# Order of the last gate-unit loads and the first tile's work in an attention, soft-MoE and top-1 MoE kernel

**Trace summary.** One profiled execution on the slowest core, in us unless ns is written; L12 is line 12 of the kernel. 1 busy time (PEld: TensorE's weight loads), 2 busy tenths in 40 slices (PEclk: granted clock), 3 DMA queues, 4 the chain that ended last, 5 costly groups with the idle time before them and its releaser, 6 DMA issues.

```text
span 422.9 us, 10028 instructions
## 1 busy us (share of the span) xinstructions
PE 391.4 (93%) x3632; PEld 302.7 (72%) x3633; DVE 260.9 (62%) x485; ACT 137.4 (32%) x307; POOL 148.6 (35%) x169
## 2 busy tenths in 40 slices
PE   7879997699888967999999999999999999999994
PEld 6668785573326534778888888888888888888883
DVE  1579998750102880796786667756686567866630
ACT  4789997331002100322222221322222221322220
POOL 3255542404000005023553346433553355433221
PEclk9999999999999988999999999999999999999999
DMA  8989996999999999767777511100111011111110
GB/s 276 362 289 394 390 272 200 392 361 428 431 425 428 423 431 389 272 223 235 251 266 230 201 53 51 51 28 28 53 50 45 10 53 51 50 30 28 53 52 6
DMA packets 31954, 87.32 MB, mean 206 GB/s; under 512 B 6252, under 2 KB 15020, under 8 KB 29868
## 3 DMA queue, kind: packets, MB, share of 16 engines
q1 hardware_dynamic: 27740, 76.66, 49.3%
q0 software_dynamic: 4032, 9.55, 6.9%
q10 hardware_dynamic: 144, 0.59, 0.3%
HBM read 77.27 MB, written 10.04 MB: 206 GB/s over the span
## 4 chain that ended last, share of the span: by engine, by line
PE 74%; DMA 14%; DVE 4%; issue 4%; ACT 3%; SPq 1%; POOL 0%; DVEq 0%; POOLq 0%
PE bank L953 49%; DMA arena<-in_moe_w 12%; PE hid L947 4%; PE hid L841 3%; PE hid L628 2%; DMA arena<-in_x 2%; PE bank L859 2%; PE bank L658 2%; PE bank L652 1%; PE bank L694 1%; PE bank L672 1%; PE hid L641 1%; ACT arena L1033 1%; PE bank L787 1%; PE bank L679 1%
## 5 line engine op out<-in xcount | busy, mean ns | idle before, releaser
L562 POOL DMA_INDIRECT out<-z,rows_to x36 | 50.1, 1392 | 120.7 <-DVE z L1505 87.6
L953 PE MATMUL bank<-parts,z 128*128 128x256 f32 x360 | 82.1, 379 | 0.0
L1155 ACT ACTIVATE z<-bank 128x256 f32<-128x256 f32 x72 | 27.7, 385 | 143.3 <-PE bank L953 143.3
L953 PEld LDWEIGHTS bank<-parts,z 128*128 128x128 f32 x360 | 67.1, 190 | 8.4
L953 PE MATMUL bank<-arena,extra 128*128 x288 | 65.3, 380 | 0.5 <-DVE z L1505 0.5
L953 PEld LDWEIGHTS bank<-arena,extra 128*128 128x128 f32 x288 | 53.8, 190 | 9.1 <-issue 1.2
L1505 DVE TENSOR_TENSOR z<-z,bank 128x256 f32<-128x256 f32 x72 | 30.0, 418 | 46.0 <-ACT z L1155 29.1
L953 PE MATMUL bank<-parts,extra 128*128 128x256 f32 x216 | 51.0, 379 | 0.0
L535 POOL DMA_INDIRECT z<-token_rows,rows_from x32 | 40.7, 1271 | 18.8 <-POOL rows_from L542 12.5
L953 PEld LDWEIGHTS bank<-parts,extra 128*128 128x128 f32 x216 | 41.0, 190 | 5.6
L953 PE MATMUL bank<-arena,z 128*128 x144 | 35.8, 391 | 0.0
(11 more groups left out here) (233 smaller groups left out, 541.5 us busy)
## 6 DMA issues: line engine op xcount, KB each, us to landing
arena<-in_moe_w SPq DMA_DIRECT2D x17, 2048.0 KB, 13.5
arena<-in_moe_w SPq DMA_DIRECT2D x28, 512.0 KB, 8.6
parts<-in_moe_w SPq DMA_DIRECT2D x5, 2048.0 KB, 14.0
arena<-in_x SPq DMA_DIRECT2D x6, 1024.0 KB, 8.4
extra<-in_moe_w SPq DMA_DIRECT2D x4, 512.0 KB, 11.6
arena<-in_moe_w SPq DMA_DIRECT2D x2, 1024.0 KB, 12.6
parts<-in_moe_w SPq DMA_DIRECT2D x1, 1536.0 KB, 11.4
arena<-in_x SPq DMA_DIRECT2D x2, 512.0 KB, 5.2
```

What stands on the lines that cost most here:

```text
L562: e.indirect_dma_start(out, bass.IndirectOffsetOnAxis(ap=rows_to[:, 2 * q + d:2 * q + d + 1], axis=0), ysb[q][d], None, bounds_check=last_ ...
L953: mm = e.matmul(to, left[:, c, :], right(c), start=(c == 0 and not add), stop=(c == 3), skip_group_check=True)
L1155: e.activation((y11, y12, y22, y21)[k], z_out[1 - q], ACT.Copy).then_inc(copies, 1)
```

**Timings so far.**

| What | Value |
|---|---|
| median time of three runs | 422.59 us |
| profiled execution, its own time | 424.97 us |
| its span in the trace | 422.9 us |
| TensorE busy | 391.4 us (93%) |
| VectorE busy | 260.9 us (62%) |
| ScalarE busy | 137.4 us (32%) |
| DMA rate, 86 to 113 us | 403 GB/s, 0.98 of the engines' time |
| DMA rate, 113 to 128 us | 428 GB/s, 1.01 |
| DMA rate, 164 to 168 us | 372 GB/s, 1.02 |
| DMA rate, 176 to 187 us | 212 GB/s, 0.59 |
| granted TensorE clock, 160 to 164 / 164 to 168 / 168 to 172 us | 0.85 / 0.72 / 1.00 |

**Reference program.**

```
scores  = x @ state.T / 8            # 8 batches, 8 heads, 512 tokens, 32 states, 64 wide
xread   = softmax(scores) @ state;  sread = softmax(scores.T) @ x
X       = concat(xread, sread)       # 4352 rows of 512
logits  = X @ phi                    # 8 experts x 4 slots
slots   = softmax(logits, over rows).T @ X
so[e]   = relu(slots[e] @ w1[e]) @ w2[e]         # 512 x 1024, 1024 x 512
Y       = softmax(logits, over slots) @ so
lg      = Y @ w_gate; e_idx = argmax(lg)          # 8 experts
h       = relu(Y[mask] @ v1[e]); out[mask] = gate * eom * (h @ v2[e])
```

**Modification.** Six gate units are loaded in fixed order. The seventh loaded is now that of expert 6, or of expert 7 if the first tile is expert 7's; two new entries (`late`) name the experts of the last two units. Then v2 of the first tile's expert is loaded into slot 0 as soon as the fifth unit's products are made there, and only then the eighth gate unit. The eighth unit's products (`hidden_weights(NE - 1)`) are made inside the first tile, after its fifth product, and the hidden layer of the second tile follows after the sixth product. ScalarE keeps a copy of the slot outputs (`soL`) for that. In the routing, the row code is multiplied into the tile one-hots by GpSimd (`tile_row`) and no longer into the lane one-hots by VectorE, and the sort comes after the fourth gate unit and no longer after the fifth. At the end of the attention the logits of the state reads are made ahead of those of the last batch's rows. Slots of the last units are shifted to match.

```diff
-SLOT = [0, 1, 2, 5, 10, 7, 4, 6] + [3, 9, 8, 0, 1, 2, 5, 4] + [7, 6, 3, 9, 8, 0, 9, 8]
+SLOT = [0, 1, 2, 5, 10, 7, 4, 6] + [3, 9, 8, 0, 1, 2, 5, 4] + [6, 3, 9, 8, 0, 7, 9, 6]
...
 # SyncE
-            for u in range(11, NU - 1):
+            for u in range(11, NU - 2):
                 load_w(u)
-            load_last()
-            wait_used(e, NU - 3)
-            e.wait_ge(sidx_ready, 1)
-            e.wait_ge(order_ready, 1)
+            e.wait_ge(order_ready, 2)
+            def load_late(i):
+                u = NU - 2 + i
+                wait_used(e, last_user(u))
+                ex = e.value_load(late[0:1, i:i + 1], min_val=NE - 2, max_val=NE - 1)
+                e.dma_start(slot(SLOT[u]), v1[bass.ds(ex, 1), :, :].rearrange("o (p c) n -> p (o c n)", p=P))\
+                 .then_inc(w_in[SLOT[u]], 16)
+            load_late(0)
+            e.wait_ge(order_ready, 3)
+            wait_used(e, last_user_of(0))
             for i in range(NE):
+                if i == 1:
+                    load_late(1)
+                    wait_used(e, NU - 3)
+                    e.wait_ge(sidx_ready, 1)
+                if i == SLOT[NU - 1]:
+                    wait_used(e, NU - 1)
                 ex = e.value_load(order[0:1, i:i + 1], min_val=0, max_val=NE - 1)
...
 # TensorE, end of the attention
+                if k == STEPS - 1:
+                    read_logits()
                 if last:
                     logits_across(k - 3)
-                if k == STEPS - 1:
-                    read_logits()
...
 # TensorE, gate units
-            for ex in range(NE):
-                if ex == NE - 1:
-                    keep_clock(16, pL)
+            for ex in range(NE - 1):
                 hidden_weights(ex)
...
 # TensorE, a tile
                 product(z_b, s3[q], made(t3[q]), add=True)
-                with live_tile(e, live, t + 1):
-                    if exists(t + 1):
-                        hidden(t + 1, 1 - q)
+                first = isinstance(t, int) and t == 0
+                if first:
+                    hidden_weights(NE - 1)
+                else:
+                    with live_tile(e, live, t + 1):
+                        if exists(t + 1):
+                            hidden(t + 1, 1 - q)
...
                 product(z_a, s4[q], kept(1, 1))
+                if first:
+                    hidden(1, 1)
...
+            keep_clock(12, pL)
             turn_c(0, 0)
...
 # VectorE, first tile
+                if isinstance(t, int) and t == 0:
+                    e.wait_ge(g_kept, NE)
+                    weights_now(1, 1)
...
-                e.tensor_scalar(lane_row[:, t, :], lane[:, :], dlane[:, t:t + 1], code_f[:, t:t + 1], ALU.is_equal, ALU.mult)\
+                e.tensor_scalar(lane_hot[:, t, :], lane[:, :], dlane[:, t:t + 1], None, ALU.is_equal)\
...
-SORT_AFTER = 4
+SORT_AFTER = 3
```

More of the change, by code:

```diff
@@ L62, in last_user, with last_user_of @@
     return before[-1] if before else None
+def last_user_of(s):
+    return [u for u in range(NU) if SLOT[u] == s][-1]
 def build(nc, x, state, phi, w1, w2, wgate, wogate, v1, v2, out, table):
@@ L112, in build @@
         gNow = [z1[:, NE * GW + GW * q:NE * GW + GW * (q + 1)] for q in range(2)]
-        lane_row = slot(LANES)[:, 0:NT * P // 2].bitcast(BF16).rearrange("p (t l) -> p t l", t=NT)
-        tile_hot = slot(LANES)[:, 2176:2176 + NT * ST].bitcast(BF16).rearrange("p (t s) -> p t s", t=NT)
+        lane_hot = slot(LANES)[:, 0:NT * P // 2].bitcast(BF16).rearrange("p (t l) -> p t l", t=NT)
+        tile_hot, tile_row = [slot(LANES)[:, 2176 + 832 * i:2176 + 832 * i + NT * ST].bitcast(BF16)
+                              .rearrange("p (t s) -> p t s", t=NT) for i in range(2)]
         z2 = sb("z2", [P, 2560])
@@ L142, in build @@
         lgT = sb("lgT", [P, P])
+        soL = z3[:, 3072:3072 + CD * NS].rearrange("p (c s) -> p c s", c=CD)
         cT = extra[:, CD * P:CD * P + TS]
@@ L177, in build @@
         tpos = sb("tpos", [1, ST], I32)
+        swap, late = sb("swap", [1, 1]), sb("late", [1, 2], I32)
         up8, turned8, texpf = sb("up8", [1, NE]), sb("turned8", [1, NE], I32), sb("texpf", [1, ST])
@@ L209, in build @@
         w_in, w_used = [sem(f"w_in{q}") for q in range(NE + 3)], sem("w_used")
-        last_in, v2_half = sem("last_in"), sem("v2_half")
+        v2_half = sem("v2_half")
         v2_in, v2_ready = [sem(f"v2_in{q}") for q in range(NE)], sem("v2_ready")
@@ L379, in load_w @@
                     e.dma_start(slot(SLOT[u])[:, a:a + step], rows[:, a:a + step]).then_inc(w_in[SLOT[u]], 16)
[L381 to L387, removed]
             for b in range(1, 5):
@@ L526, in _ @@
             e.memset(hTm, 0.0).then_inc(ht_zero, 1)
+            e.wait_ge(id_ready, 2)
+            e.wait_ge(tiles_ready, 1)
+            e.tensor_tensor(tile_row, tile_hot, code[:, :].bitcast(F32).unsqueeze(2).to_broadcast([P, NT, 2 * ST]),
+                            ALU.mult).then_inc(tiles_ready, 1)
             e.wait_ge(sidx_ready, 1)
@@ L888, in hidden_weights @@
                     e.wait_ge(g_kept, ex - 3)
+                if ex == NE - 1:
+                    e.wait_ge(sot_ready, 2)
+                left = soL if ex == NE - 1 else soT
                 w = slot(SLOT[u]).rearrange("p (c n) -> p c n", c=CD)
                 for c in range(CD):
-                    if ex == NE - 1 and c == CD - 1:
-                        e.wait_ge(last_in, 16)
                     for q in range(4):
-                        mm = e.matmul(pG[ex % 4][32 * q:32 * q + 32, 0:GW], soT[:, c, 0:NS],
+                        mm = e.matmul(pG[ex % 4][32 * q:32 * q + 32, 0:GW], left[:, c, 0:NS],
                                       w[:, c, GW * q:GW * q + GW], start=(c == 0), stop=(c == CD - 1))
@@ L908, in sort_rows @@
             def sort_rows():
-                e.wait_ge(tiles_ready, 1)
+                e.wait_ge(tiles_ready, 2)
                 for t in range(NT):
                     e.wait_ge(lane_ready, t + 1)
-                    mm = e.matmul(pT[:, 0:2 * ST], lane_row[:, t, :], tile_hot[:, t, :], start=(t == 0), stop=(t == NT - 1))
+                    mm = e.matmul(pT[:, 0:2 * ST], lane_hot[:, t, :], tile_row[:, t, :], start=(t == 0), stop=(t == NT - 1))
                 mm.then_inc(sort_psum, 1)
             e.wait_ge(l2_copied, 2)
-            for ex in range(NE):
-                if ex == NE - 1:
-                    keep_clock(16, pL)
+            for ex in range(NE - 1):
                 hidden_weights(ex)
@@ L1013, in _, with keep_reads @@
                              ACT.Copy, scale=SCALE).then_inc(pre_copied, 1)
+            def keep_reads(q):
+                e.wait_ge(srt_psum, q + 1)
+                e.activation(srT[:, q, :, :].rearrange("p g (b n) -> p b g n", b=4),
+                             pX[q][:, :].rearrange("p (b g n) -> p b g n", b=4, g=G), ACT.Copy).then_inc(srt_copied, 1)
             def exp_tokens(b, i):
@@ L1040, in _ @@
                                      ACT.Copy, scale=1.0 / SCALE).then_inc(pre_copied, 1)
+                if k == STEPS - 1:
+                    keep_reads(1)
                 if 0 <= k - 3 < NB:
@@ L1070, in _ @@
                         e.activation(sT[i], pS[i][:, :], ACT.Copy).then_inc(st_copied, 1)
[L1071 to L1077, removed]
+                if k == NB:
+                    keep_reads(0)
                 if k == STEPS - 1:
@@ L1133, in _ @@
             e.dma_start(table[FIRST_ROW:TABLE, :].rearrange("(p t) w -> p (t w)", p=P), z2[:, 0:NT * ROWW]).then_inc(table_out, 16)
-            for ex in range(2, NE):
+            e.wait_ge(sot_ready, 1)
+            e.activation(soL[:, :, :], soT[:, :, 0:NS], ACT.Copy).then_inc(sot_ready, 1)
+            for ex in range(2, NE - 1):
                 keep_g(ex)
@@ L1163, in step @@
                 copy_out(t, q, 2)
+                if isinstance(t, int) and t == 0:
+                    keep_g(NE - 1)
                 with live_tile(e, live, t + 1):
@@ L1336, in _ @@
             e.wait_ge(l2_copied, 2)
-            code_f = code[:, :].bitcast(F32)
             lgate, lout = l2[:, :, 0:NE], l2[:, :, NE:2 * NE]
@@ L1409, in _ @@
             e.wait_ge(texp_step, 2)
-            e.tensor_scalar(texp[:, 0:ST], texpf[:, :], float(NE - 1), None, ALU.min).then_inc(texp_ready, 1)
+            e.tensor_scalar(swap[:, :], texpf[:, 0:1], float(2 - NE), 0.0, ALU.add, ALU.max).then_inc(texp_step, 1)
+            e.wait_ge(texp_step, 3)
+            e.tensor_scalar(texp[:, 0:ST], texpf[:, :], float(NE - 1), swap[:, 0:1], ALU.min, ALU.subtract)\
+             .then_inc(texp_ready, 1)
+            e.tensor_scalar(late[:, 0:1], swap[:, :], float(NE - 2), None, ALU.add).then_inc(order_ready, 1)
+            e.tensor_scalar(late[:, 1:2], swap[:, :], -1.0, float(NE - 1), ALU.mult, ALU.add).then_inc(order_ready, 1)
             e.tensor_scalar(tpos[:, :], texpf[:, :], float(NE - 1), texpf[:, 0:1], ALU.min, ALU.subtract).then_inc(texp_ready, 1)
@@ L1414, in _ @@
```

(7 more changed lines are left out.)

**Effect.** Run time went up by 0.58%.

The changed kernel takes 426.85 us (median of nine runs, 424.49 to 428.92) where the kernel before took 424.85 us beside it (nine runs): a ratio of 1.0058, 95% interval 1.003 to 1.0086. It is slower, by 2.0 us in the medians, where about 1 us less was forecast. The profiled execution took 426.85 us, with a span of 424.8 us.

A forecast was written before the change was run, and what follows sets the result against it. The prediction took full DMA queues to bound the kernel from 86 to 176 us, and TensorE from 187.23. Its terms, 3.2 - 2.6 + 0.5, made about 1 us faster: 421.5 us, 8 times in 10 between 418.5 and 424.

The forecast's parts named there:

- the part forecast as a gain of 0.5 us: End of the attention: state reads put first shorten the stretch before 86 us by perhaps 0.9 us; queues may pass on half.
- The earlier start of the first tile: Before the first tile: with its second-layer load ahead of the eighth gate unit, it starts at 169.7 instead of 172.94, gaining 3.2 us.
- the seventh unit's products: On TensorE before the first tile: they still end at 164.24 us.
- the twelve transpositions that keep the clock up: On TensorE before the first tile: they take 2.2 us, by the sixteen that took 2.96 us.
- The longer first tile: In the first tile: it grows from 14.3 to about 16.9 us, giving 2.6 back of the 3.2 gained.
- The added products: In the first tile: the eighth unit's products, which stood in a DMA wait, now take 1.98 us there.
- The stall: After the second tile's hidden layer: one product covers 1.9 of the output sum's 3.0 us, a 1.1 us stall, against 0.45 before.
- The late load: Strongest slower way: sort holds the fifth unit's products, slot 0 comes free late, first load starts after queue ran dry: 424.5 us.
- The shorter routing: In the routing before the first tile: it is shorter and hides behind the loads, with no term in the sum.

**Why the prediction was wrong.**

The forecast was about 1 us faster, 421.5 us, in a range of 418.5 to 424; the kernel came out 0.58% slower (0.30 to 0.86%), 426.85 us beside 424.85.

**The main cause** is the part forecast as a gain of 0.5 us: making the logits of the state reads ahead of those of the last batch's rows. Put alone into the kernel before, it costs 0.33% (0.11 to 0.54%), 1.4 us, by the middle figures over half of the loss. When it is taken out of the changed kernel, the ratio falls from 1.0058 to 1.0021 (0.9991 to 1.005), which agrees but by itself isn't clear of noise. The forecast took it that TensorE would be done sooner, and let the queues pass on half of 0.9 us. What it missed is in the timeline of the kernel before, which had 0.85 us of TensorE standing still in the middle of the reads, put down to "issue". In all eight kernels traced (before, changed and six variants) that stop comes behind the same 44th product after the last turn of attention weights, and TensorE goes on 2.8 to 3.6 us after that turn. In the old order the row logits are made before it; in the new they fall behind it. The first w2 load waits for the row logits, since they free its slot: its issue ends 3.9 to 5.3 us after the turn in the five kernels with the reads first, and 2.3 us in the three without. The next loads come late too, and in four of the five traces TensorE's granted clock falls to 0.50 behind the stop. So the load queues move 260 to 371 GB/s in the 18 us from the turn on, and 376 to 393 in the old order. The loads are the limit up to the gate units, so the first gate-unit product comes 59.8 to 63.2 us after the turn and not 58.1 to 58.4. How the cost divides between the late first load, the stop, the clock and ScalarE's copy of the reads, which moves ahead with them, wasn't run.

**The earlier start of the first tile**, forecast as 3.2 us, came out in its size: counted from the first gate-unit product, the first tile's first product comes 34.13 us after it and not 37.34, 3.21 us sooner. But that was partly luck. The forecast let the seventh unit's products end where they had ended, held by that unit's arrival. In the trace the products of the fifth to seventh units stand behind the sort, up to 167.62 us, 29.96 us after the first gate-unit product and not 28.64. From there to the first tile the forecast had 5.5 us, and it took 4.17: the twelve transpositions that keep the clock up took 1.53 us and not 2.2, and the stretch from the turn of the combine weights to the tile 2.88 and not 3.3. The two errors, 1.3 us each, cancel. And the sums of the tile have a limit of their own: in VectorE's program both first tiles' combine weights come before them, and the last gather for those lands at 171.02 us.

**The longer first tile**, forecast as 2.6 us, is 3.56 us (14.29 to 17.85), so it gives the start back and 0.35 us more. The added products were sized right, 1.93 us. The stall was not: the next tile waits 1.44 us for VectorE's output sum, where 1.1 was forecast. From the end of the hidden layer to the end of that sum it is 2.93 us, as forecast (3.0), but another 0.44 us pass before the product starts, and these the forecast left out. TensorE also waits 0.28 us for the copy of the gate unit, and the run of products is broken in two places and not one. With the products left out, the second tile's first product comes 2.51 us sooner after the first gate-unit product than before, and 2.86 us sooner than in the changed kernel: so the early start is worth 2.5 us in the traces, and the products with what they push back cost 2.9. In the times the ratio is 1.0025 (0.999 to 1.0059), about 1.4 us below the changed kernel's, with an interval that allows none.

**The late load**, named as the strongest way to the slower side, did come: the sort ahead of the fifth unit's products held slot 0, the load was issued at 163.88 us, and the queues moved 17 GB/s from 160 to 164 us. But taking it away gave no time back. With the sort put back behind the fifth unit, the load was issued at 159.12 us with the queues full, and the kernel took 1.0104 times the time before (1.0069 to 1.0138). The gathers ran beside the loads then, the last took 7.50 us and not 5.81, and VectorE's sums for the first tile began 1.07 us later after the first gate-unit product.

**The shorter routing**, forecast to hide behind the loads, is neither shorter nor hidden. VectorE's 34 one-hots, the marks by which TensorE sorts the rows, take 8.37 us in the changed kernel and 7.63 before. One of them shows 3008 ns, and that is while GpSimd multiplies the codes into the tile one-hots. The six kernels with this routing all show the same 8.4 us. The row numbers come 1.15 us later after the first gate-unit product (22.20 us, before 21.05), and they are on the chain of the first tile. What that costs by itself wasn't run.

With the state reads in their old place and the eighth unit's products left out, the kernel is at 0.9985 (0.9949 to 1.002) of the time before. So the two named costs, the read order and the products in the tile, together account for the loss (by the terms as measured, 3.21 - 3.56 - 1.4, the kernel would be some 1.8 us slower). What the earlier load is worth by itself is at most half a per cent and may be nothing. What makes TensorE stop behind the 44th product stays open. In all eight traces the DMA view, read in stretches of 0.1 us, counts one packet of the instruction queue 0.4 to 1.1 us after the turn (at 78.3 us before and 76.6 in the changed kernel), and TensorE goes on 2.1 to 2.5 us after it. That fits a wait for instructions, but no run changed it, so it isn't shown.

**What to carry to other kernels.**

Ask of an idle time put down to "issue" whether it belongs to a place in the instruction stream: work moved across that place moves ahead of or behind the stop, and the transfer that waits for it moves too. A load put earlier pays only up to the next thing on the way, here the row gathers and VectorE, whose program had other work ahead, so follow each engine's order up to the first instruction that needs the load. And work moved out of a wait into a full tile costs its own time and that of whatever it pushes back: here 1.93 us of products made the tile 3.56 us longer.

**What the runs showed of the hardware.**

VectorE's one-hots (bfloat16, 128 x 128) of the changed kernel, by line (duration min/median/max in ns, first and last start), and GpSimd's multiplication in its timeline:

```profile
L1458 DVE TENSOR_SCALAR arena<-lane,extra x34: 235/236/3008, 150.8 to 158.9; 128x128 bf16<-128x128 bf16 x34
```

```profile
151.03 3.07 POOL L545 TENSOR_TENSOR arena<-arena,code 128x1632 bf16<-128x1632 bf16 x1 [50.76 <-DVE arena L1455]
```

Without the second multiplication an operation took 236 ns, where it took 295 in the kernel before. The starts were 162 ns apart (31 operations in 5.11 us) and not 222 (34 in 7.63 us); but one operation stood for 3008 ns, about as long as GpSimd's (3071 ns). The Trainium skill, "SBUF — State Buffer", section "Who interferes with whom", says that GpSimd and some of VectorE's modes share a pair of ports, and that the one that comes second is blocked for the whole instruction of the other. This trace agrees, with 3008 beside 3071 ns. Without such a block the 34 operations, started 162 ns apart, would take an estimated 5.6 us.

The gathers of rows (34 numbers each) took longer beside full load queues: in the kernel before, the first one took 6.3 us from the issue at 157.84 us to the use at 164.12 beside 402 to 432 GB/s of loads, and in the changed kernel, with the queues nearly empty, 2.7 us (161.05 to 163.73).
